# Moving the negated row maximum of a top-k softmax from ScalarE to VectorE

## The edit

The negated scaled maximum of a group (128x3) is no longer written by a ScalarE activation ahead of the exponentials, but by a VectorE tensor_scalar that stands behind the three MATCH_REPLACE8 of the first round. Its input is the first of the 32 kept values of each tile, its output is contiguous. ScalarE waits for it alone.

```diff
             def exps(p, par, g):
                 gp = (GROUPS * par + g) % 2
-                act.wait_ge(max_found, TILES * p + GROUP * (g + 1))
-                nc.scalar.activation(neg_max[:, gp, :], best[:, gp, :, 0, 0], ACT.Copy, scale=-SCALE).then_inc(neg_max_ready, 1)
                 act.wait_ge(neg_max_ready, GROUPS * p + g + 1)
                 for j in range(GROUP):
                     nc.scalar.activation(probs[:, gp, j, :], scores[:, GROUP * g + j, :], ACT.Exp,
...
                         nc.vector.match_replace(left[:, j, :], best[:, gp, j, r, :], src, MASKED).then_inc(dve_step, 1)
                         steps.used += 1
+                    if r == 0:
+
+                        nc.vector.tensor_scalar(neg_max[:, gp, :], best[:, gp, :, 0, 0], -SCALE, None, ALU.mult).then_inc(neg_max_ready, 1)
```

## What the kernel has to compute

```python
scores = scale * np.matmul(q, k.transpose(0, 1, 3, 2))      # 4 x 8 x 576 x 576
kth = np.partition(scores, -top_k, axis=-1)[..., -top_k:-top_k + 1]
scores = np.where(scores >= kth, scores, -1000000000.0)
scores = scores - np.max(scores, axis=-1, keepdims=True)
attn = np.exp(scores)
attn = attn / (np.sum(attn, axis=-1, keepdims=True) + 1e-09)
attn_out = np.matmul(attn, v)
x = attn_out.transpose(0, 2, 1, 3).reshape(B * S, H * D)
h = x @ w_in
x = (np.maximum(h, 0.0) + alpha * np.minimum(h, 0.0)) @ w_out
# then a switch MoE with 8 experts on x
```

## Where the time went without the edit

| what | value |
|---|---|
| median of three runs | 1148.4 us (1147.19 to 1148.82) |
| the profiled execution, its own time | 1147.19 us |
| span of the profiled execution | 1145.4 us |
| PE busy | 930.3 us (81%) |
| VectorE (DVE) busy | 917.0 us (80%) |
| ScalarE (ACT) busy | 625.7 us (55%) |
| GpSimd (POOL) busy | 430.1 us (38%) |

### One profiled run, no edit

One profiled execution on the slowest core, in us unless ns is written; L12 is line 12 of the kernel. 1 busy time (PEld: TensorE's weight loads), 2 busy tenths in 40 slices (PEclk: granted clock), 3 DMA queues, 4 the chain that ended last, 5 costly groups with the idle time before them and its releaser, 6 DMA issues.

```text
span 1145.4 us, 22588 instructions
## 1 busy us (share of the span) xinstructions
PE 930.3 (81%) x6288; PEld 624.0 (54%) x6289; DVE 917.0 (80%) x2013; ACT 625.7 (55%) x1335; POOL 430.1 (38%) x577
## 2 busy tenths in 40 slices
PE   5246468898899889888988998899879886499796
PEld 3123246575667557665766675566657564244343
DVE  5899999999999999999999999999999242311111
ACT  3866748737955785587469547855872451011010
POOL 0146627612840582267128414821681000101010
PEclk7556579999999999999999999999999798699999
DMA  7910101004001300310030013003000366445630
GB/s 227 335 32 21 31 22 33 22 2 115 9 21 52 72 0 21 93 31 21 1 103 21 21 47 78 0 21 84 12 1 1 123 230 227 145 137 171 205 127 18
DMA packets 98661, 84.08 MB, mean 73 GB/s; under 512 B 69117, under 2 KB 77309, under 8 KB 98049
## 3 DMA queue, kind: packets, MB, share of 16 engines
q1 hardware_dynamic: 94544, 78.56, 22.5%
q0 software_dynamic: 1488, 3.15, 0.9%
q10 hardware_dynamic: 2528, 1.18, 0.4%
HBM read 72.64 MB, written 11.53 MB: 73 GB/s over the span
## 4 chain that ended last, share of the span: by engine, by line
PE 56%; POOL 12%; issue 11%; ACT 10%; DMA 5%; DVE 4%; POOLq 1%; SPq 1%; ACTq 0%; DVEq 0%
PE acc L583 16%; PE acc L552 8%; PE sc L523 6%; PE acc L570 5%; PE pt_full L541 5%; POOL pos_part L347 5%; DMA arena<-in_moe_w_dram 4%; PE sc L687 3%; POOL arena L349 3%; PE pt_full L754 2%; POOL arena L1319 2%; PE acc L598 2%; PE acc L592 2%; ACT arena L823 1%; PE pt_full L762 1%
## 5 line engine op out<-in xcount | busy, mean ns | idle before, releaser
L1037 DVE MAX8 best<-arena 128x8 f32<-128x576 f32 x576 | 403.7, 743 | 8.0 <-issue 4.3
L1050 DVE MATCH_REPLACE8 arena<-best,arena 128x576 f32<-128x576 f32 x432 | 315.9, 739 | 0.0
L1319 POOL TENSOR_SCALAR arena<-arena,row_inv 128x576 f32<-128x576 f32 x144 | 105.5, 749 | 369.6 <-DVE row_inv L1067 369.6
L570 PE MATMUL acc<-arena 128*128 (+1 forms) x1536 | 202.5, 286 | 28.3 <-ACT neg_part L862 26.1
L583 PE MATMUL acc<-arena 128*128 128x288 f16 x1536 | 201.8, 288 | 2.9 <-DVE arena L351 2.9
L570 PEld LDWEIGHTS acc<-arena 128*128 128x128 f16 x1536 | 146.4, 98 | 79.3 <-issue 37.5
L583 PEld LDWEIGHTS acc<-arena 128*128 128x128 f16 x1536 | 149.4, 99 | 49.4 <-issue 9.7
L541 PE MATMUL pt_full<-ident,arena 128*128 128x128 f32 x576 | 102.0, 305 | 73.7 <-ACT arena L836 36.5
L814 ACT ACTIVATE arena<-sc 128x576 f32<-128x576 f32 x144 | 92.1, 642 | 84.9 <-PE sc L523 68.0
L1055 DVE SCALAR_TENSOR_TENSOR arena<-arena,best 128x576 f32<-128x576 f32 x144 | 130.0, 949 | 2.3 <-ACT arena L823 2.3
L541 PEld LDWEIGHTS pt_full<-ident,arena 128*128 128x128 f32 x576 | 73.1, 155 | 104.0 <-issue 65.4
(11 more groups left out here) (171 smaller groups left out, 1029.1 us busy)
## 6 DMA issues: line engine op xcount, KB each, us to landing
arena<-in_moe_w_dram SPq DMA_DIRECT2D x64, 512.0 KB
nat<-in_v_dram SPq DMA_DIRECT2D x64, 128.0 KB, 2.2
nat<-in_k_dram SPq DMA_DIRECT2D x60, 128.0 KB, 2.8
x_rows<-x2n SPq DMA_DIRECT2D x24, 192.0 KB, 2.4
out_dram<-x2n SPq DMA_DIRECT2D x24, 192.0 KB, 2.6
nat<-in_q_dram SPq DMA_DIRECT2D x64, 64.0 KB, 2.1
arena<-in_moe_w_in_dram SPq DMA_DIRECT2D x4, 1024.0 KB, 7.3
arena<-in_moe_w_out_dram SPq DMA_DIRECT2D x4, 1024.0 KB, 13.5
```

The source lines that it names most:

```text
L570: last = nc.tensor.matmul(dst[:, 0:HALF], win16[:, a, d, f * P:(f + 1) * P], xT16[:, bass.ds(row + d, 1), b, :].rearrange("p b s -> p (b s)"),
L1037: nc.vector.max(best[:, gp, j, r, :], src).then_inc(max_found if r == 0 else dve_step, 1)
L1050: nc.vector.match_replace(left[:, j, :], best[:, gp, j, r, :], src, MASKED).then_inc(dve_step, 1)
L1319: nc.gpsimd.tensor_scalar(probs[:, gp, j, :], probs[:, gp, j, :], row_inv[:, gp, j:j + 1], 1.0, ALU.mult, ALU.mult)\
```

## Forecast, written ahead of the run

The prediction took VectorE to set the pace in the attention. Queue slots of 3.4 us plus GpSimd stalls of 5 us minus 2 us given back made about 6 us slower, 1154 us, range 1148 to 1163.

## Timing with the edit

Slower: a run takes 0.66% more time than it did.

The changed kernel took 1154.95 us (median of six runs, 1152.83 to 1159.69) beside 1148.33 us for the kernel before. The ratio is 1.0066, with a 95% interval of 1.0046 to 1.0088: 6 to 7 us slower, against the 1154 us and +6 us forecast.

A forecast was written before the change was run, and what follows sets the result against it.

The forecast's parts named there:

- VectorE sets the pace: In two 150 us attention stretches VectorE is busy 150 and 147 us, so an added VectorE instruction is paid in full.
- The undisturbed price: In VectorE's queue, each of the 48 added operations costs at least a slot: 48 x 0.07 = 3.4 us.
- The wait for GpSimd: On VectorE, the new TENSOR_SCALAR stalls until GpSimd operations end; guessed at 5 us, a third of 15 us.
- the stride of 32 elements: The new operation's input is strided, row_den's is not, so it may run in another form; a reason for under 15 us.
- The other reason: In every second pass GpSimd has only its three multiplies to do; a reason to take 5 us instead of 15.
- the rate: Stalls as frequent as those of row_den's TENSOR_SCALAR, 454 ns on average against 150 undisturbed, would lose 15 us over 48.
- What the removal gives back: Without ScalarE's 48 copies, VectorE regains idle time for exponentials before its masked multiply: 2.3 us in 7 waits, summed as 2.
- The strongest counter-case: The operation never stalls; waits and masked-multiply shifts cover its 3.4 us: 1148 us or little less (within 0.2%: 0.20; faster: 0.10).

## Looking back

### Why the prediction was right

The main cause: the change puts a TENSOR_SCALAR into the queue of VectorE, which is busy for over 98% of the attention, and that operation can't run while certain GpSimd operations do. There is one for each of the 48 groups of three score tiles. The 47 of them between the first and the last reciprocal took 8.97 us of the queue: 3.3 us for their places (0.07 us each) and 5.7 us of waiting for GpSimd to end an operation. Adding the operation alone, with its result unused and ScalarE's copy kept, made the kernel 0.57% slower (interval 0.32 to 0.82%); the whole change made it 0.66% slower, and 0.63% when it was run again.

That VectorE sets the pace held. The attention grew by 8.46 us and the span by 8.2.

The undisturbed price, forecast at 48 x 0.07 = 3.4 us, was right. A TENSOR_REDUCE of the same size at the same place, which never waited, took 2.98 us in all.

The wait for GpSimd, forecast at 5 us as a guess, measured 5.7. That the size was right is luck in good part, for one of the two reasons for it was wrong: that the stride of 32 elements might take the operation out of the form that waits. It waited all the same. It took 1.52 us, in place of 0.15, where a GpSimd scaling of 128x2048 was under way, and 0.35 us at two of six places in each loop step (a loop step is two passes of three groups). The other reason, that GpSimd would have finished its three multiplies, holds where it has nothing else; but in the first group of each pass two subtractions follow the multiplies at once, and the operation ran into the first. Half of the waiting, 2.7 us, came from two places ahead of the loop where GpSimd scales weights. The prediction took its rate from the mean of row_den, the other small TENSOR_SCALAR of a group, and had not looked there: about half of that mean's excess over 0.15 us is two waits as well, of 3.3 and 3.8 us, ahead of the loop. So the rate was that of a few long meetings and not of a typical one.

That GpSimd is what it waits for was shown by the ends and by the form. 17 of the 48 operations took over 0.25 us, and each ended 0.02 to 0.03 us after a GpSimd operation did. With the TENSOR_REDUCE in its place, which leaves out the factor, no instance took over 150 ns, beside the same 1.97 us GpSimd operation that had cost the TENSOR_SCALAR 1.4 us. The Trainium skill, in "SBUF — State Buffer", section "SBUF: two separate sides", says that VectorE and GpSimd share a pair of ports as an exclusive lock, which a VectorE operation needs in a two-port mode. "VectorE: DVE Perf Modes" of the Trainium skill, in its perf-mode tier table, gives float32 tensor_scalar such a mode and tensor_reduce none. The traces agree with both: 1.52 us against 0.14 us beside the same operation.

How much of the kernel's time these waits are worth is less certain than their sum in one trace. With the TENSOR_REDUCE the kernel was 0.23% above the one before (interval -0.02 to 0.48%), about what the removal of the copy cost alone. With the first two passes left on ScalarE it was 0.31% above (0.17 to 0.45%). Measured by the change's 0.63 to 0.66%, that gave back 4.6 to 4.9 us and 3.7 to 4.0 us, beside 6.0 and 3.1 us less in the operation itself; but the intervals overlap those of the change. A wait can also take the place of another one: with the operation added and the copy kept, the same two waits of 1.4 us lengthened the first 11 groups (those ahead of the loop and the first loop step) by only 0.7 us, since row_den lost a wait of 3.3 us there.

What the removal gives back, forecast at 2 us: the idle time of VectorE did fall by 2.2 us in the trace of the change. But that was this execution's luck as much as the change. With ScalarE's copy taken away and nothing added, the kernel did not get faster at all (0.25% slower, interval 0.05 to 0.46%), and a second trace of the change had 2.8 us of waits for the exponentials instead of 0.3. The step "the removal gives back the waits" therefore failed for the kernel as a whole. The small waits that it meant did shrink, from some 0.3 us to 0.11 or less at the same point of the loop. What the runs showed beside them: other waits hang on where TensorE's half-clock stretches fall. At clock 0.50 eight score matmuls took 2.29 us instead of 1.24, ScalarE got its tile late, and VectorE stood still for 1.75 us. One loop step later, at clock 1.00 and with the same idle time of TensorE ahead of it, it was 0.37 us. All eight waits of over 1.5 us for the exponentials that the traces hold, in five of the eight, come during such a stretch or within 3.4 us of its end. Whether the removal by itself moves these stretches to worse places, or whether the 0.25% is scatter, is open; its interval nearly touches zero.

Not foreseen was 2.65 us more in the masked multiplies, 2.1 of it in the first 11 groups. These are held up beside GpSimd operations too: one took 4.61 us beside a GpSimd operation of 4.21 us, where most take 0.8 us. What raised their sum here was not isolated. With 0.9 us less elsewhere it nearly made up the rest of the sum: 9.0 + 2.65 - 2.2 - 1.0 = 8.5 us. So the forecast of about 6 us met the measured 6.6 us with its main cause right, and with the other terms partly offsetting each other.

The strongest counter-case, that the operation never waits and its place is covered by what the removal gives, fell on both counts.

The delayed start of the exponentials, a rival for the cause, is ruled out as the main one. The value now comes behind three MATCH_REPLACE8, some 2.2 us later, and ScalarE stood idle for it for 16.8 us; but VectorE then waited for the exponentials for 0.3 us only. With the operation moved ahead of the MATCH_REPLACE8 ScalarE idled 8.2 us, and the kernel took 1164.4 us instead of some 1155.

### What to carry to other kernels

A small operation put on the engine that is full costs its place in the queue and, on VectorE beside a working GpSimd, the rest of whatever GpSimd operation it meets; look for the longest such operation, also in the set-up ahead of the loop. Choose the instruction by its form: a TENSOR_REDUCE over one element did not wait where a TENSOR_SCALAR did (it does not apply the factor, which then has to go elsewhere). Do not put it right behind the instruction whose result it needs: in the run that did so, VectorE stood idle for 0.10 us ahead of each. Relieving an engine that has slack bought nothing here, even where the trace showed short waits for it.

### What the runs showed of the hardware

A float32 TENSOR_SCALAR of 128x3 waits for GpSimd even with an input stride of 32 elements, and ends 0.02 to 0.03 us after the GpSimd operation does. Where GpSimd runs two operations back to back, it gets in after the first (0.35 us beside two of some 0.72 us). A TENSOR_REDUCE (135 to 150 ns) does not wait.

A half-clock stretch of TensorE reached an engine two steps away: with eight matmuls 1.05 us longer, VectorE's wait was 1.75 us where it was 0.37 us at full clock. Traces of one kernel differ in this: the change had no such wait in its first trace and one of 1.71 us in its second, and the kernel with the operation added alone had two, of 2.10 and 2.15 us. These are as large as the 2 us that the removal was expected to bring, so single traces cannot settle such effects here.
